# A fused attention, Fourier and gated MLP kernel: a 64-row spread matrix, one copy of W's tail on GpSimd, the last gate in halves, and re-ordered calls

### Which function is being tuned?

```python
# 1 linear attention: features are products of two 8-wide projections
a, b = S1 @ x, S2 @ x                      # for q and for k
phi  = outer(a, b).reshape(..., 64)
num  = phi(q) @ (phi(k).T @ v);  den = phi(q) @ sum(phi(k)) + 1e-6
x = num / den
# 2 Fourier mixing, then a normalised MLP
u = x + real(fft(fft(x, axis=1), axis=2))
x = u + relu(norm(u) @ w_ch1) @ w_ch2      # 128 -> 512 -> 128
# 3 spatially gated MLP
h = relu(x @ w_in);  u, v = split(h)       # 512 each
v_s = w_spatial @ norm(v) + b_spatial      # 1088 x 1088, the largest product
out = (u * v_s) @ w_out
```

### Which lines change?

The 0/1 spread matrix is loaded as 64 rows (before, 128 rows with both halves alike) and rounded twice, into the upper and lower half. `w_tb`'s copy of W's last rows is made by a GpSimd copy and no longer by ScalarE. The last gate product is cut into two halves of 176 columns, and the last projection multiplies each half by an unrounded tile of `w_out` that is loaded late, in place of the two parts of the rounded one. On all four compute engines calls trade places; the larger moves of GpSimd and of TensorE are shown.

```diff
+        wo_last = sb("wo_last", [P, DM], over="ds_sb")
+        last_cols = ((0, CHUNKS[NC - 1][1] // 2), (CHUNKS[NC - 1][1] // 2, CHUNKS[NC - 1][1]))
 # SyncE
-                sp.dma_start(ex_raw, expand).then_inc(ld_expand, 16)
+                sp.dma_start(ex_raw[0:64], expand).then_inc(ld_expand, 16)
+            def load_wo_last():                  # called after store(1, 2)
+                sp.wait_ge(dft_cos, 2 * B)
+                sp.wait_ge(dft_sin, 2 * B)
+                sp.dma_start(wo_last[:], w_out[(K2 - 1) * P:K2 * P, :]).then_inc(ld_last, 16)
 # GpSimd
+            def w_tail_copy():
+                pool.wait_ge(ld_w[(NT - 1) % 2], 16 * ((NT - 1) // 2 + 2))
+                pool.tensor_copy(w_tb[0:TAIL, :], stage[(NT - 1) % 2][0:TAIL, :]).then_inc(w_copied, 1)
...
+            x2_rest(0, 0)
+            x2_rest(0, 1)
             w_rest_of(5, 0)
             w_rest_of(5, 1)
-            x2_rest(0, 0)
             w_rest_of(5, 2)
-            w_rest_of(6, 0)
-            w_rest_of(6, 1)
-            w_rest_of(6, 2)
-            w_rest_of(7, 0)
-            x2_rest(0, 1)
+            v_rest(0, 0)
             u_rest(1, 0)
...
+            v_rest(0, 3)
+            w_rest_of(6, 0)
+            w_rest_of(6, 1)
+            w_rest_of(6, 2)
+            w_rest_of(7, 0)
+            v_rest(0, 4)
             w_rest_of(7, 1)
             w_rest_of(7, 2)
-            v_rest(0, 3)
-            v_rest(0, 4)
+            w_tail_copy()
 # ScalarE
                 else:
-                    act.wait_ge(setup, 9)
-                    act.activation(w_tb[0:TAIL, :], stage[n % 2][0:TAIL, :], ACT.Copy)
                     act.activation(w_ta[:], stage[n % 2][:], ACT.Copy).then_inc(w_rounded, 1)
             def round_b():
                 act.wait_ge(ld_b, 32)
+                act.wait_ge(setup, 9)
             def x2_round(b, c):
                 if b == 1:
                     act.wait_ge(w_rest, NC * (NT - 1))
                     act.wait_ge(w_tail, 2)
+                    act.wait_ge(w_copied, 1)
             def expand_round():
                 act.wait_ge(ld_expand, 16)
-                act.activation(ex_sb[:], ex_raw, ACT.Copy).then_inc(ex_ready, 1)
+                for r in (0, 64):
+                    last = act.activation(ex_sb[r:r + 64], ex_raw[0:64], ACT.Copy)
+                last.then_inc(ex_ready, 1)
 # VectorE: gate(3, 2, 3) becomes gate_half(0), gate_half(1)
+            def gate_half(half):
+                i = B * NC * K2 - 1
+                a, z = last_cols[half]
+                dve.wait_ge(u_relu, i + 1)
+                dve.wait_ge(s_done, i + 1)
+                dve.wait_ge(g_used, i - 1)
+                nc.vector.tensor_tensor(gT[:, i % 2, a:z], s_bank(NC - 1, K2 - 1)[:, a:z], u_sb[:, i % 2, a:z],
+                                        ALU.mult).then_inc(gate_done, 1)
 # TensorE: project(3, 2, 3) becomes project_end(0), project_end(1)
-                if j == B * NC * K2 - 1:
-                    pe.wait_ge(gate_done, j + 1)
-                    for w in wo_sb:
-                        last = mm(out, w[:, d, :].bitcast(F32), gT[:, j % 2, 0:tn], False, w is wo_sb[1])
+            def project_end(half):
+                j = B * NC * K2 - 1
+                a, z = last_cols[half]
+                if half == 0:
+                    pe.wait_ge(ld_last, 16)
+                pe.wait_ge(gate_done, j + 1 + half)
+                mm(XP[1][:, a:z], wo_last[:], gT[:, j % 2, a:z], False, half == 1).then_inc(g_used, 1)
...
             dft_over_d(0, 0)
             dft_over_d(0, 1)
+            query(1, 0, 1)
             dft_over_d(0, 2)
-            query(1, 0, 1)
+            ab(1, 1)
...
+            numden(1, 0)
             center_u(0, 2)
             variance(0, 0)
             ab(1, 2)
             up(0, 0, 0)
             up(0, 0, 1)
-            numden(1, 0)
+            query(1, 2, 0)
             up(0, 0, 2)
-            query(1, 2, 0)
+            down(0, 0, 0)
...
+            down(0, 2, 0)
+            down(0, 2, 1)
+            v_half(0, 1)
             up(0, 2, 2)
+            v_half(0, 2)
             up(0, 2, 3)
-            down(0, 2, 0)
-            v_half(0, 2)
-            down(0, 2, 1)
+            v_half(0, 3)
             down(0, 2, 2)
+            down(0, 2, 3)
+            spatial(0, 0, 0, 0, 1)
             center_u(1, 0)
-            down(0, 2, 3)
-            v_half(0, 3)
```

More of the change, by code:

```diff
@@ L1670, in _ @@
             gate(2, 2, 2)
+            gate(2, 2, 3)
             v_stats(3, 4)
             v_norm(3, 4)
-            gate(2, 2, 3)
             v_stats(3, 5)
+            v_norm(3, 5)
             v_stats(3, 6)
-            v_norm(3, 5)
             v_stats(3, 7)
@@ L1692, in _ @@
             gate(3, 2, 2)
-            gate(3, 2, 3)
+            gate_half(0)
+            gate_half(1)
         @block.tensor
@@ L2102, in _ @@
             up(1, 0, 0)
+            spatial(0, 0, 1, 1, 2)
             up(1, 0, 1)
             variance(1, 2)
-            v_half(0, 5)
+            spatial(0, 0, 2, 2, 3)
+            v_half(0, 6)
+            spatial(0, 0, 0, 2, 3)
             up(1, 0, 2)
-            spatial(0, 0, 2, 2, 3)
+            spatial(0, 0, 0, 3, 4)
+            down(1, 0, 0)
             spatial(0, 0, 1, 2, 3)
-            down(1, 0, 0)
-            v_half(0, 6)
             up(1, 0, 3)
+            v_half(0, 7)
@@ L2112, in _ @@
             down(1, 0, 1)
-            spatial(0, 0, 0, 2, 4)
-            v_half(0, 7)
             down(1, 0, 2)
             up(1, 1, 0)
+            spatial(0, 0, 0, 4, 5)
+            up(1, 1, 1)
+            spatial(0, 0, 1, 3, 4)
+            spatial(0, 0, 2, 3, 4)
             down(1, 0, 3)
-            up(1, 1, 1)
-            spatial(0, 0, 0, 4, 5)
-            spatial(0, 0, 1, 3, 4)
+            spatial(0, 0, 3, 2, 3)
             v_half(0, 8)
+            spatial(0, 0, 2, 4, 5)
+            up(1, 1, 2)
@@ L2122, in _ @@
+            spatial(0, 0, 2, 5, 6)
+            down(1, 1, 0)
+            up(1, 1, 3)
             spatial(0, 0, 1, 4, 5)
-            spatial(0, 0, 2, 3, 4)
-            up(1, 1, 2)
-            down(1, 1, 0)
             down(1, 1, 1)
-            up(1, 1, 3)
-            spatial(0, 0, 2, 4, 5)
-            spatial(0, 0, 3, 2, 3)
+            spatial(0, 0, 3, 3, 4)
+            down(1, 1, 2)
             up(1, 2, 0)
-            down(1, 1, 2)
+            spatial(0, 0, 3, 4, 6)
+            spatial(0, 0, 0, 5, 6)
@@ L2155, in _ @@
+            gate_u(0, 0, 3)
             spatial(0, 0, 2, 8, 9)
-            spatial(0, 1, 0, 0, 2)
             spatial(0, 0, 3, 8, 9)
             project(0, 0, 0)
+            keys(2, 0)
+            spatial(0, 1, 0, 1, 2)
+            project(0, 0, 1)
             spatial(0, 1, 1, 0, 1)
-            gate_u(0, 0, 3)
+            keys(2, 1)
+            spatial(0, 1, 0, 2, 4)
+            ab(2, 0)
+            gate_u(0, 1, 0)
             spatial(0, 1, 1, 1, 3)
-            keys(2, 0)
-            keys(2, 1)
@@ L2164, in _ @@
-            project(0, 0, 1)
-            spatial(0, 1, 1, 3, 4)
-            spatial(0, 1, 0, 2, 6)
-            ab(2, 0)
-            kv(2, 0)
-            query(2, 0, 0)
-            gate_u(0, 1, 0)
+            kv(2, 0)
+            spatial(0, 1, 0, 4, 5)
+            gate_u(0, 1, 1)
+            query(2, 0, 0)
+            kv(2, 1)
+            query(2, 0, 1)
+            spatial(0, 1, 1, 3, 4)
+            spatial(0, 1, 0, 5, 6)
             spatial(0, 1, 1, 4, 5)
-            spatial(0, 1, 0, 6, 7)
@@ L2196, in _ @@
-            spatial(0, 1, 3, 0, 2)
+            gate_u(0, 2, 0)
+            spatial(0, 1, 3, 0, 1)
+            spatial(0, 1, 2, 6, 8)
+            spatial(0, 1, 3, 1, 2)
+            spatial(0, 1, 2, 8, 9)
             query(2, 2, 0)
-            spatial(0, 1, 2, 8, 9)
+            spatial(0, 1, 3, 2, 4)
             numden(2, 1)
-            spatial(0, 1, 3, 2, 3)
-            gate_u(0, 2, 0)
+            spatial(0, 2, 0, 0, 1)
             query(2, 2, 1)
-            spatial(0, 2, 0, 0, 1)
@@ L2272, in _ @@
-            spatial(1, 0, 2, 3, 4)
-            up(2, 0, 3)
-            down(2, 0, 0)
-            spatial(1, 0, 0, 1, 2)
-            v_half(1, 7)
-            down(2, 0, 1)
+            project(0, 2, 2)
+            v_half(1, 6)
+            spatial(1, 0, 1, 0, 1)
+            spatial(1, 0, 2, 1, 3)
+            spatial(1, 0, 0, 0, 1)
+            project(0, 2, 3)
+            up(2, 0, 2)
+            spatial(1, 0, 3, 1, 2)
+            down(2, 0, 0)
+            spatial(1, 0, 1, 1, 2)
+            down(2, 0, 1)
@@ L2278, in _ @@
+            spatial(1, 0, 0, 1, 3)
+            v_half(1, 7)
+            spatial(1, 0, 3, 2, 3)
+            up(2, 0, 3)
+            spatial(1, 0, 3, 3, 4)
+            spatial(1, 0, 2, 3, 4)
             down(2, 0, 2)
+            down(2, 0, 3)
+            spatial(1, 0, 0, 3, 4)
+            spatial(1, 0, 1, 2, 3)
+            v_half(1, 8)
             up(2, 1, 0)
-            spatial(1, 0, 3, 2, 3)
```

(206 more changed lines are left out.)

921 lines of the change are left out of this document (420 added, 501 removed).

### What does the profiler show before the change?

The page is one execution under the profiler, slowest core; times in us unless marked ns, Lnnn a source line. Parts: engine busy times, 40 slices in busy tenths (PEclk is TensorE's granted clock), DMA queues, the critical chain, the costliest instruction groups (busy, mean ns, idle before and its releaser), DMA issues.

```text
span 447.6 us, 6698 instructions
## 1 busy us (share of the span) xinstructions
PE 435.1 (97%) x2519; PEld 409.4 (91%) x2519; DVE 220.0 (49%) x483; ACT 208.2 (47%) x457; POOL 157.2 (35%) x160
## 2 busy tenths in 40 slices
PE   8899897999999999999999999999999999999997
PEld 7578786999999999999999999999999999999996
DVE  2667788896353525766433545385531036601000
ACT  3675987774334525653442442665432144522111
POOL 3035953852420204732320120862324125532210
PEclk9999999899999999999999999999999999999999
DMA  7943331000310000000120000000000000000000
GB/s 257 267 158 103 100 100 51 1 2 2 117 41 18 1 0 18 1 18 0 62 95 19 0 2 4 14 16 2 1 0 20 0 18 0 18 0 2 17 18 16
DMA packets 7771, 17.65 MB, mean 39 GB/s; under 512 B 735, under 2 KB 3935, under 8 KB 7649
## 3 DMA queue, kind: packets, MB, share of 16 engines
q1 hardware_dynamic: 7740, 17.23, 12.1%
HBM read 15.00 MB, written 2.23 MB: 38 GB/s over the span
## 4 chain that ended last, share of the span: by engine, by line
PE 88%; DVE 3%; ACT 3%; POOL 3%; DMA 2%; issue 1%; DVEq 0%; ACTq 0%; POOLq 0%
PE spatial L1699 51%; PE hidden L1699 20%; PE front L1699 17%; POOL w_lo L371 2%; DMA stage<-wT 2%; ACT w_hi L579 1%; POOL u_lo L380 0%; DVE early L1226 0%; DVE turned L1224 0%; DVE stream L1326 0%; DVE stream L1322 0%; DVE vn L1387 0%; DVE early L1236 0%; POOL w_lo L365 0%; ACT u_hi L683 0%
## 5 line engine op out<-in xcount | busy, mean ns | idle before, releaser
L1699 PE MATMUL spatial<-w_hi,v_hi 128*128 128x352 f32 (+1 forms) x384 | 128.8, 335 | 0.0
L1699 PE MATMUL spatial<-w_lo,v_hi 128*128 128x352 f32 (+1 forms) x384 | 125.8, 328 | 0.0
L1699 PE MATMUL spatial<-w_hi,v_lo 128*128 128x352 f32 (+1 forms) x384 | 125.8, 327 | 0.0
L401 POOL TENSOR_TENSOR g_lo<-late,g_hi 128x352 fp32r<-128x352 f32 (+1 forms) x47 | 45.9, 980 | 175.8 <-ACT g_hi L752 175.8
L1400 DVE TENSOR_TENSOR late<-spatial,late 128x352 f32<-128x352 f32 (+1 forms) x48 | 25.5, 533 | 102.7 <-PE spatial L1699 64.0
L1699 PEld LDWEIGHTS spatial<-w_hi,v_hi 128*128 128x128 f32 x384 | 72.3, 188 | 2.3 <-DVE late L1400 0.3
L1699 PEld LDWEIGHTS spatial<-w_lo,v_hi 128*128 128x128 f32 x384 | 72.3, 188 | 1.7
L1699 PEld LDWEIGHTS spatial<-w_hi,v_lo 128*128 128x128 f32 x384 | 72.1, 188 | 0.0
L422 POOL TENSOR_TENSOR v_lo<-vn,v_hi 128x512 fp32r<-128x512 f32 x32 | 42.8, 1342 | 48.5 <-ACT v_hi L740 48.5
L752 ACT ACTIVATE g_hi<-late 128x352 fp32r<-128x352 f32 (+1 forms) x47 | 23.5, 502 | 44.8 <-DVE late L1400 44.8
L761 ACT ACTIVATE late<-hidden 128x352 f32<-128x352 f32 (+1 forms) x40 | 18.6, 464 | 40.9 <-PE hidden L1699 25.8
(11 more groups left out here) (222 smaller groups left out, 868.4 us busy)
## 6 DMA issues: line engine op xcount, KB each, us to landing
stage<-wT SPq DMA_DIRECT2D x8, 544.0 KB, 3.7
v_sb<-vN SPq DMA_DIRECT2D x4, 576.0 KB, 5.8
stream<-qT SPq DMA_DIRECT2D x3, 544.0 KB, 6.1
out<-o_sb SPq DMA_DIRECT2D x8, 176.0 KB, 1.8
ds_sb<-dft_s SPq DMA_DIRECT2D x1, 1164.5 KB
early<-kT SPq DMA_DIRECT2D x2, 576.0 KB, 3.8
out<-o_sb SPq DMA_DIRECT2D x4, 192.0 KB, 1.9
early_next<-kT SPq DMA_DIRECT2D x1, 576.0 KB, 7.5
```

The lines of the kernel that those rows point to most:

```text
L401: pool.tensor_tensor(g_part[1][:, i % 2, 0:tn], gT[:, i % 2, 0:tn], g_part[0][:, i % 2, 0:tn].bitcast(F32), ALU.subtract).then_inc(g_split, 1)
L1699: return nc.tensor.matmul(out, lhsT, rhs, start=start, stop=stop)
```

### How long did it take before?

| | before |
|---|---|
| median of 3 runs | 448.3 us (447.8 to 451.32) |
| profiled execution, its own time | 449.4 us |
| its span in the profile | 447.6 us |
| TensorE busy / VectorE / ScalarE / GpSimd | 435.1 / 220.0 / 208.2 / 157.2 us |
| granted clock of TensorE, mean | 0.995 |
| share of the chain that ended last: TensorE | 88% |
| one ScalarE rounding of a 128 x 1088 tile of W, in that chain | 1.10 us |
| GpSimd, six remainders of W in a row, in that chain | 5.53 us |

### Faster or slower?

The edit hardly moved the run time (-0.44%).

| | before | after |
|---|---|---|
| median, 20 runs each | 449.76 us (447.8 to 451.5) | 447.18 us (446.53 to 449.18) |
| profiled execution, its own time | 449.4 us | 446.73 us |
| its span in the profile | 447.6 us | 444.9 us |
| mean granted clock of TensorE in it | 0.995 | 1.000 |

The ratio after to before is 0.9956, with a 95% interval of 0.9944 to 0.9969: 2.0 us less (0.0044 x 449.8), between 1.4 and 2.5. The three runs that the prediction started from had a median of 448.3 us; over 20 runs the same kernel stands at 449.76 us. Every ratio in this document compares executions in the fast state alone; one execution of 454.80 us, in the last experiment, is left out of its ratio for that reason.

The account below looks back on a forecast made before the run. TensorE was taken to bound the kernel, with no idle from 100 us on. From 448.3 us, 0.9 us for the last matmuls and 1.8 us for the first 100 us were subtracted: 445.6 us, range 442.3 to 449.0 us.

Parts of the forecast that it names:

- the front: First 100 us: a lost ScalarE rounding and moved calls take about a third off TensorE's three largest waits, 1.8 us.
- the end: Last projection: one unrounded weight saves 0.73 us, the gate in halves 0.15 us, together about 0.9 us.
- the earlier start: Last projection: its first matmul starts when half the gate is done, 0.26 us less a fixed cost, counted as 0.15 us.
- the three waits: TensorE's largest waits, in the first 80 us: 1.9, 1.8 and 1.6 us, ending on chains of ScalarE, VectorE and GpSimd.
- the granted clock of 0.91 in the row: One 10 us slice within the first 80 us, TensorE busy for only 7.64 us; cited with the waits.
- ScalarE's lost rounding: First 100 us: removing ScalarE's rounding of W's tail, 1.10 us for 1,088 columns, comes off this stretch.
- The matrix's two ScalarE instructions: Early in a serial chain at the start: the spread matrix takes two where one stood, counted against the gain, unsized.
- The way to the other side: 80 to 110 us: GpSimd splits W's last tiles late, a hole of 5 to 7 us opens, giving about 452 us.
- No idle from 100 us on, so nothing to gain: From 100 us on TensorE shows no idle and its middle products are only reordered, so time comes from elsewhere.

Follow-up runs that it names:

- the last experiment: Kernel after with the copy of W's last rows for `w_tb` back on ScalarE, GpSimd's copy removed: 448.44 us against 449.6, ratio 0.9969.
- the parts: Kernel before with the 64-row spread matrix and GpSimd's copy of W's last rows, all else old: 450.24 us against 449.34, ratio 1.0027.

### Why was the prediction right and wrong?

**The direction was right; the starting point and the reason for the front's share were not.** 445.6 us were predicted, 2.7 us below a kernel put at 448.3 us; the kernel measured 447.18 us, inside the range, at a ratio of 0.9956, which is 2.0 us (1.4 to 2.5). The largest error of the sum is its first term: 448.3 us was the median of three runs, and twenty runs have 449.76 us, 1.5 us more. The subtracted 2.7 us were 0.9 us for the end and 1.8 us for the front.

**The main cause of the gain is a drop of TensorE's clock that mostly no longer happens.** In the kernel before, TensorE stood idle for 1.9 us up to 76.7 us and for 0.46 us soon after, waiting for VectorE and GpSimd; behind that the granted clock of two slices of 2 us was 0.53 and 0.62 in the profile. By their mean clock (under 0.998) 32 of 52 executions of the kernel before had a drop somewhere, and 1 of 20 of the kernel after. With the kernel before left as it was and seven useless matmuls in that idle time, 1 of 12 had one; the same stretch of useful matmuls behind the hole then took 5.84 us and not 6.83, the front was 1.2 us shorter, and the time fell by 1.2 us (ratio 0.9973, 0.9956 to 0.9990) although no useful matmul came earlier. An execution that has the drop pays 1.0 to 1.2 us for it. Over all executions that is about 0.7 us (1.2 times the fall from 32 in 52 to 1 in 20, an estimate), so the average gain of 2.0 us holds about as much from the drop as from the end. The Trainium skill, "TensorE: Matmul & The Clock Gate", section "What's actually happening", says that the gate grants half or all of the clock according to how busy TensorE has been, and that its timing is not tied to the kernel's start. The 0.50 of a full slice and the differing executions agree with it.

**The end was sized nearly right.** I had put 0.9 us on one unrounded weight in place of two and on the gate in halves. The stretch went from 2.06 to 1.36 us in the traces, 0.70 us; with the new end alone the kernel took 448.15 us against 449.34 (ratio 0.998, 0.9959 to 1.0002). Matmuls gave 0.63 us (1.46 to 0.83), the earlier start 0.07 and not 0.15: the first matmul starts 0.50 us behind the gate product's start, where it was 0.57.

**The step that failed is the front: "about a third of the 5.3 us of the three waits to go, 1.8 us", because ScalarE loses a rounding and moved calls fill holes.** All three waits went, and TensorE's idle time in the front fell by 1.7 us, from 5.1 to 3.4 us. But the front got shorter by the drop alone, as far as the traces show. From batch 0's first transform matmul to the first output projection the old order takes 90.63 us in an execution without the drop (idle for 5.3 us of it) and 90.96 us with useless matmuls in the hole; the kernel after takes 90.78 us; the profiled execution before, with the drop, takes 92.18 us. So of the 1.4 us that the front gained in the profiled pair, 1.2 us is the clock, which the sum had no term for, and the order's own share is at most 0.2 us. Why nearly the same matmuls count 2 us more busy time when they stand closer together, 87.4 us against 85.3, stays open. I had read the granted clock of 0.91 in the row and not put a price on it, although 0.09 of its 10 us, and about as much in the slice of 80 to 90 us, come to 1.7 us at most. That 1.8 us was forecast and 1.4 us measured in the traces is luck.

**ScalarE's lost rounding did not pay as argued.** With the matrix and the tail copy alone, in the old order, the kernel took 450.24 us against 449.34 (ratio 1.0027, 1.0011 to 1.0044). The wait of 1.9 us ended on VectorE and stayed, and GpSimd's copy held back a remainder of v, behind which TensorE lost 0.7 us from 92.5 to 99.7 us in the trace; what makes up the rest of the 1.2 us stays open. The matrix's two ScalarE instructions, which the prediction had set against the gain, delayed the matmul that waits for them by only 0.04 us. In the new order W's last tile is loaded late and stands on the path at 91 to 101 us: the new order alone has a wait of 1.8 us there and no gain clear of noise (448.69 us against 449.34, ratio 1.0005, 0.9985 to 1.0026), the kernel after one of 0.8 us. With the tail put back on ScalarE in the kernel after, the two waits on the remainders of v were 0.6 us longer and the ratio to before 0.9969 (0.9948 to 0.9991), which does not set it apart from the kernel after.

**The way to the other side was half real.** The hole of 5 to 7 us that I feared where W's last tiles are split late is there, with 1.8 us in the new order alone, and 0.8 us in the kernel after. With only the middle of the new order the kernel was indeed slower, 450.95 us against 449.34 (ratio 1.0045, 1.0029 to 1.0062).

**"No idle from 100 us on, so nothing to gain" missed a little.** The windows that this rested on ended at 150 us. From the first output projection to the last output copy, with the old end, lists that are old there took 325.3 to 325.8 us in four traces and the new order 325.0 in one; adding 0.7 us for the new end gives 325.2 for the kernel after and 325.6 for the old order with the new end. That is about 0.4 us for the later part of the order, by traces of single executions that differ among themselves by as much; no run tested it by itself. The drop over all executions (0.7), the end (0.7) and this (0.4) add up to 1.8 us, within the interval of 1.4 to 2.5 us.

### What carries over to other kernels?

Read the granted clock in fine slices behind every idle of the engine that bounds the kernel: the idle is seen, the slow matmuls behind it count as busy. Useless matmuls in a hole tell in one run what the clock costs, apart from what the missing work costs; multiply by the share of executions that have the drop. Less idle time is not yet less time: compare two moments of the work itself. A relief on one engine and a new order may each be worth nothing or less alone and something together: here the new end, the parts and the new order, each alone and each known to about 1 us, add up to 0.5 us slower by their ratios, and together they are 2.0 us faster. So each must be tried with the other in place. And take the starting point of a forecast from more than three runs when the change is smaller than their spread.

### What did the runs show of the hardware?

- Less idle than I had thought brings the clock down: 0.82 us busy in each of two slices of 2 us, with work between two waits of 1.9 and 0.46 us, were followed by 0.53 and 0.62. The same two waits 2.6 us later, in an execution whose front began 2.8 us late, were not followed by a drop. The slice from 82 us on is at 1.00 again; TensorE had been busy since 78 us.
- At the lower clock the matmuls of 352 columns started about every 0.29 us (78.58, 78.88, 79.17 us), at the full one every 0.16 us (78.34, 78.50, 78.66 us in the trace with the hole filled).
- The clock fell elsewhere as well. In the profiled execution of the kernel after with the tail on ScalarE, whose inputs came late (first transform matmul at 29.63 us), three slices at the front ran at half the clock; the first is shown:

```profile
26.00:28.00 2.00, 2.00 (x12) 2.00 (x10) 1.96 (x8) 1.41 (x4) 0.00 (x0) 0.50 0.72 267
```

- The start of the front, batch 0's first transform matmul, differs by up to 3.6 us between executions of kernels that begin alike (26.40 to 29.98 us), which is more than the whole change; comparing two traces needs moments behind it.
- GpSimd copied the 64 x 1088 tail into rounded form in 1.09 us, ScalarE took 1.11 us for the same. On GpSimd the copy held back a remainder of v in the old order, and ScalarE's next call started 1.0 us later (93.92 us against 92.88).
